# Attention's transposes moved from TensorE to transposing DMAs on 16-bit halves

## The diff under test

From block 1 on (the attention of 18 of the 24 tiles) the two groups of transposes of each tile are gone from TensorE. In their place ScalarE copies the lower and the upper 16 bits of the float32 values into two planes of a buffer of 16-bit integers (`halves`, `x_halves`), one DMA with a transpose turns both planes (128 x 1024 elements of 2 bytes), and ScalarE writes the turned planes back interleaved (`join`, `x_join`). For x, ScalarE then makes `xT_hi` from the joined values and VectorE `xT_lo`, both now reading SBUF. The new buffers lie over ones that are free then. Attention's steps and the routing's dot products stand at other sites in these blocks; block 0, and the prologue before it, keep their transposes. The loads of routing weights are issued after block 0's loads and not ahead of them, and the loads of q, k and v are ordered among the turning DMAs.

```diff
+ATTENTION_STEPS = ("scores", "exp", "halves", "sum", "join", "values", "scaled", "x_halves", "x_join", "x_low")
+ATTENTION = attention_at((3, 5, 7, 7, 10, 11, 11, 13, 17, 18), (7, 8, 12, 11, 16, 17, 18, 19, 23, 24),
+                         (13, 14, 18, 17, 22, 23, 24, 25, 28, 30))
-ATTENTION = []
-for _j, _b in enumerate((5, 13, 21)):
-    ATTENTION += [(_b, "scores", _j), (_b + 1, "exp", _j), (_b + 4, "probs", _j), (_b + 4, "sum", _j),
-                  (_b + 6, "values", _j), (_b + 8, "x", _j)]
-DOTS = (4, 5, 6, 6, 7, 8, 8, 10, 10, 11, 12, 14, 14, 15, 16, 16, 18, 18, 19, 20, 22, 22, 23, 24, 24, 26, 26)
+DOTS = (4, 5, 5, 6, 8, 9, 10, 10, 12, 13, 14, 14, 15, 16, 16, 18, 19, 20, 20, 21, 22, 22, 24, 25, 26, 26, 27)
...
+            def turn_halves(B, j):
+                sp.wait_ge(halves_done, 2 * dma_tile(B, j) + 2)
+                wait(sp, joined, 2 * dma_tile(B, j))
+                carry(sp)
+                sp.dma_start_transpose(halvesT[:, :, :].rearrange("p t (h q) -> p (t h) q", q=P),
+                                       halves[:, :, :].rearrange("p t n -> p (t n)")).then_inc(halves_turned, 16)
...
             def run(B):
+                if by_dma(B) and not is_last(B):
+                    following_qk(B, 0)
+                    for n in range(BT):
+                        store(B - 1, n)
+                    turn_halves(B, 0)
+                    following_qk(B, 1)
+                    following_v(B, 0)
+                    turn_halves(B, 1)
+                    turn_x_halves(B, 0)
+                    following_qk(B, 2)
+                    following_v(B, 1)
+                    turn_halves(B, 2)
+                    turn_x_halves(B, 1)
+                    following_v(B, 2)
+                    turn_x_halves(B, 2)
...
+                elif step == "halves":
+                    act.wait_ge(exp_done, T + 1)
+                    act.wait_ge(v_full, T)
+                    wait(act, halves_turned, 16 * dma_tile(B, j))
+                    both = probs[:, par_of(half, j), :, :, :].rearrange("p h a k -> p (h a k)").bitcast(U16).rearrange(
+                        "p (n t) -> p n t", t=2)
+                    for t in range(2):
+                        act.activation(halves[:, t, :], both[:, :, t], ACT.Copy).then_inc(halves_done, 1)
+                elif step == "join":
+                    act.wait_ge(halves_turned, 16 * (dma_tile(B, j) + 1))
+                    both = probsT[:, :, :].rearrange("p h q -> p (h q)").bitcast(U16).rearrange("p (n t) -> p n t", t=2)
+                    for t in range(2):
+                        act.activation(both[:, :, t], halvesT[:, t, :], ACT.Copy).then_inc(joined, 1)
...
+                elif step == "x_join":
+                    D3 = dma_tile(B, j)
+                    act.wait_ge(x_halves_turned, 16 * (D3 + 1))
+                    wait(act, h_full, FT * B)
+                    raw = xT_raw[:, 1 - half, :, j * P:(j + 1) * P]
+                    both = raw.bitcast(U16).rearrange("p c (n t) -> p c n t", t=2)
+                    for t in range(2):
+                        act.activation(both[:, :, :, t], x_halvesT[:, t, :].rearrange("p (c n) -> p c n", n=P),
+                                       ACT.Copy).then_inc(x_joined, 1)
+                    act.wait_ge(x_joined, 2 * D3 + 2)
+                    act.activation(xT_hi[:, 1 - half, :, j * P:(j + 1) * P], raw, ACT.Copy).then_inc(xhi_done, 1)
...
+                elif step == "x_low":
+                    dve.wait_ge(xhi_done, T + 1)
+                    c = slice(j * P, (j + 1) * P)
+                    dve.tensor_tensor(xT_lo[:, 1 - half, :, c], xT_raw[:, 1 - half, :, c],
+                                      xT_hi[:, 1 - half, :, c].bitcast(F32), ALU.subtract).then_inc(xlo_done, 1)
```

More of the change, by code:

```diff
@@ L25 @@
 I32 = mybir.dt.int32
+U16 = mybir.dt.uint16
 ALU = mybir.AluOpType
@@ L36, with attention_at @@
 NOWHERE = 1.0e6
-DMA_SCRATCH = 4096
-ATTENTION = []
+DMA_SCRATCH = 2048
+ATTENTION_FIRST = []
 for _j, _b in enumerate((5, 13, 21)):
-    ATTENTION += [(_b, "scores", _j), (_b + 1, "exp", _j), (_b + 4, "probs", _j), (_b + 4, "sum", _j),
-                  (_b + 6, "values", _j), (_b + 8, "x", _j)]
-DOTS = (4, 5, 6, 6, 7, 8, 8, 10, 10, 11, 12, 14, 14, 15, 16, 16, 18, 18, 19, 20, 22, 22, 23, 24, 24, 26, 26)
+    ATTENTION_FIRST += [(_b, "scores", _j), (_b + 1, "exp", _j), (_b + 4, "probs", _j), (_b + 4, "sum", _j),
+                        (_b + 6, "values", _j), (_b + 8, "x", _j)]
+ATTENTION_STEPS = ("scores", "exp", "halves", "sum", "join", "values", "scaled", "x_halves", "x_join", "x_low")
+def attention_at(*sites):
+    return [(site, step, j) for j, of_tile in enumerate(sites) for step, site in zip(ATTENTION_STEPS, of_tile)]
+ATTENTION = attention_at((3, 5, 7, 7, 10, 11, 11, 13, 17, 18), (7, 8, 12, 11, 16, 17, 18, 19, 23, 24),
+                         (13, 14, 18, 17, 22, 23, 24, 25, 28, 30))
+DOTS = (4, 5, 5, 6, 8, 9, 10, 10, 12, 13, 14, 14, 15, 16, 16, 18, 19, 20, 20, 21, 22, 22, 24, 25, 26, 26, 27)
 DOTS_LAST = (4, 4, 5, 5, 6, 6, 7, 7, 8, 8, 9, 9, 10, 10, 11, 11, 12, 12, 13, 13, 14, 14, 15, 15, 16, 16, 17)
@@ L67, in steps_of @@
     out = {}
-    for site, step, j in sorted((ATTENTION if attention else []) + ((ROUTER if attention else ROUTER_LAST) if router else [])):
+    for site, step, j in sorted((ATTENTION if attention and router else ATTENTION_FIRST if attention else []) + ((ROUTER if attention else ROUTER_LAST) if router else [])):
         out.setdefault(site, []).append((step, j))
@@ L115, in sb @@
                 size *= n
-            size = (size * (2 if dt == BF16 else 4) + 31) // 32 * 32
+            size = (size * (2 if dt in (BF16, U16) else 4) + 31) // 32 * 32
             where = at[0] if offset is None else offset
@@ L133, in program @@
         xT_hi = sb("xT_hi", [P, 2, DC, BN], F32R)
+        O_XT_LO = at[0]
         xT_lo = sb("xT_lo", [P, 2, DC, BN], F32R)
+        xT_raw = sb("xT_raw", [P, 2, DC, BN], offset=O_XT_LO)
         O_RING = at[0]
@@ L151, in program @@
         probs = sb("probs", [P, 2, HP, 2, WIN])
+        O_PROBST = at[0]
         probsT = sb("probsT", [P, HP, P])
+        O_XSB = at[0]
         x_sb = sb("x_sb", [P, HP, 2, HD])
         O_IDENT = at[0]
+        halvesT = sb("halvesT", [P, 2, HP * P], U16)
+        x_halves = sb("x_halves", [P, 2, HP * 2 * HD], U16)
         ident = sb("ident", [P, P])
@@ L197, in program @@
         assert at_pre[0] <= O_QKV, at_pre[0]
+        halves = sb("halves", [P, 2, HP * 2 * WIN], U16, offset=O_PROBST)
+        x_halvesT = sb("x_halvesT", [P, 2, HP * P], U16, offset=O_XSB)
         in_raw = sb("in_raw", [P, DC, F], offset=O_IN_LO)
@@ L283, in program @@
         sum_done = sem("sum_done")
+        halves_done = sem("halves_done")
+        halves_turned = sem("halves_turned")
+        joined = sem("joined")
+        x_halves_done = sem("x_halves_done")
+        x_halves_turned = sem("x_halves_turned")
+        x_joined = sem("x_joined")
+        xlo_done = sem("xlo_done")
         rsum_done = sem("rsum_done")
@@ L396, in x_bank, with by_dma, dma_tile @@
             return (h_ps[:, 0, :], h_ps[:, 1, :], s_ps[:, 0, :])[j] if is_first(B) else turn[:, 0, :]
+        def by_dma(B):
+            return B >= 1
+        def dma_tile(B, j):
+            return BT * (B - 1) + j
         def wait_probs_turned(eng, B, j):
@@ L401, in wait_probs_turned @@
                 wait(eng, first_full, j + 1)
+            elif by_dma(B):
+                eng.wait_ge(halves_done, 2 * dma_tile(B, j) + 2)
             else:
@@ L408, in wait_x_turned @@
                 wait(eng, first_x_full, j + 1)
+            elif by_dma(B):
+                eng.wait_ge(x_joined, 2 * dma_tile(B, j) + 2)
             else:
@@ L415, in wait_probs_taken @@
                 wait(eng, first_free, j + 1)
+            elif by_dma(B):
+                eng.wait_ge(joined, 2 * dma_tile(B, j) + 2)
             else:
@@ L507, in store, with turn_x_halves, following_qk, following_v @@
                 sp.dma_start(out[rows, :], x1[:, j, :]).then_inc(x1_st[j], 16)
+            def turn_halves(B, j):
[4 more added lines that the diff above has]
+                                       halves[:, :, :].rearrange("p t n -> p (t n)")).then_inc(halves_turned, 16)
+            def turn_x_halves(B, j):
+                sp.wait_ge(x_halves_done, 2 * dma_tile(B, j) + 2)
+                carry(sp)
+                sp.dma_start_transpose(x_halvesT[:, :, :].rearrange("p t (h q) -> p (t h) q", q=P),
+                                       x_halves[:, :, :].rearrange("p t n -> p (t n)")).then_inc(x_halves_turned, 16)
+            def following_qk(B, j):
+                T = tile_of(B, j)
+                if T < NT - 1:
+                    sp.wait_ge(s_full, T + 1)
+                    load_qk(T + 1, flat(q_sb), flat(k_sb), qk_ld)
+            def following_v(B, j):
+                T = tile_of(B, j)
+                if T < NT - 1:
+                    sp.wait_ge(v_full, T + 1)
```

(53 more changed lines are left out.)

## The computation

```
# attention: 4 x 8 heads, 768 tokens, head size 64; chunks of 32 queries
for c in range(S // 32):
    k_full = concat([mem_k (8 rows), k[c*32-16 : c*32+40]])      # 64 keys per chunk
    scores = q_c @ k_full.T / 8
    a = exp(scores - max(scores)); a = a / (sum(a) + 1e-9)
    out[c] = a @ v_full
# x is out as 3072 tokens x 512
h = x @ w_in                    # 512 x 2048
x = (h * cos(h)) @ w_out        # 2048 x 512
# then for every token: skip score, argmax expert of 8, gate, and
# x + gate * (relu(x @ w1[e]) @ w2[e]) where the skip score is positive
```

## Baseline

| | before |
|---|---|
| time, median of 3 | 814.84 us (814.66 to 816.37) |
| profiled execution: its own time, its span | 816.44 us, 814.8 us |
| TensorE busy, share of the span | 800.5 us, 98% |
| VectorE busy | 608.3 us, 75% |
| ScalarE busy | 467.8 us, 57% |
| GpSimd busy | 75.6 us, 9% |
| granted TensorE clock, mean | 0.997 |
| DMA | 96.15 MB, mean 118 GB/s |

### Its profile

One profiled execution on the slowest core, in us unless ns is written; L12 is line 12 of the kernel. 1 busy time (PEld: TensorE's weight loads), 2 busy tenths in 40 slices (PEclk: granted clock), 3 DMA queues, 4 the chain that ended last, 5 costly groups with the idle time before them and its releaser, 6 DMA issues. The chain is left out here.

```text
span 814.8 us, 18268 instructions
## 1 busy us (share of the span) xinstructions
PE 800.5 (98%) x7362; PEld 708.6 (87%) x7362; DVE 608.3 (75%) x1378; ACT 467.8 (57%) x824; POOL 75.6 (9%) x96
## 2 busy tenths in 40 slices
PE   7999999999999999999999999999999999999997
PEld 4888888898888888888888888889988889999996
DVE  4677868868886887688778868877965887855563
ACT  3778665565556666655665565565465655553441
POOL 1100000020001000100100010001021422222000
PEclk9999999999999999999999999999999999999999
DMA  7972032204121420322032204202207597556300
GB/s 276 389 240 66 27 118 65 66 27 144 66 66 20 158 72 27 104 80 66 27 117 69 74 17 144 66 1 94 89 1 253 195 399 301 199 181 251 123 15 28
DMA packets 43005, 96.15 MB, mean 118 GB/s; under 512 B 9503, under 2 KB 9503, under 8 KB 42784
## 3 DMA queue, kind: packets, MB, share of 16 engines
q1 hardware_dynamic: 39424, 88.59, 31.4%
q0 software_dynamic: 3488, 6.30, 2.3%
HBM read 80.52 MB, written 17.00 MB: 120 GB/s over the span
## 5 line engine op out<-in xcount | busy, mean ns | idle before, releaser
L899 PE MATMUL h_ps<-xT_hi,in_hi 128*128 128x384 f32 x512 | 179.8, 351 | 0.1
L899 PE MATMUL h_ps<-xT_hi,in_lo 128*128 128x384 f32 x512 | 172.7, 337 | 0.0
L899 PE MATMUL h_ps<-xT_lo,in_hi 128*128 128x384 f32 x512 | 172.0, 336 | 0.0
L913 PE MATMUL y_ps<-out_hi,g_lo 128*128 128x512 f32 x384 | 151.8, 395 | 0.0
L913 PE MATMUL y_ps<-out_lo,g_hi 128*128 128x512 f32 x384 | 151.4, 394 | 0.0
L913 PE MATMUL y_ps<-out_hi,g_hi 128*128 128x512 f32 x384 | 150.3, 391 | 0.3 <-DVE g_lo L1476 0.3
L1384 DVE CUSTOM_DVE_ANT_0 products<-x,w_rep 128x512 bf16<-128x512 f32 x189 | 129.9, 687 | 2.4
L1164 ACT ACTIVATE us<-h_ps 128x384 f32<-128x384 f32 x128 | 62.3, 486 | 109.7 <-PE h_ps L899 108.8
L1188 ACT ACTIVATE us<-us 128x384 f32<-128x384 f32 x128 | 67.3, 526 | 90.9 <-DVE us L1472 90.5
L899 PEld LDWEIGHTS h_ps<-xT_hi,in_hi 128*128 128x128 f32 x512 | 96.2, 188 | 5.0 <-DVE xT_lo L1364 0.3
L899 PEld LDWEIGHTS h_ps<-xT_lo,in_hi 128*128 128x128 f32 x512 | 96.4, 188 | 2.1
(11 more groups left out here) (209 smaller groups left out, 1310.3 us busy)
## 6 DMA issues: line engine op xcount, KB each, us to landing
raw_b<-w SPq DMA_DIRECT2D x32, 512.0 KB, 6.4
raw_a<-w SPq DMA_DIRECT2D x32, 512.0 KB, 6.9
k_sb<-qk SPq DMA_DIRECT2D x22, 512.0 KB, 4.6
v_sb<-v SPq DMA_DIRECT2D x22, 512.0 KB, 3.9
x_mid<-x SPq DMA_DIRECT2D x24, 256.0 KB, 5.0
out<-x SPq DMA_DIRECT2D x24, 256.0 KB, 5.3
q_sb<-qk SPq DMA_DIRECT2D x22, 256.0 KB, 3.3
in_raw<-w_in SPq DMA_DIRECT2D x4, 1024.0 KB, 7.4
```

Of the source, the lines that this page charges most:

```text
L899: last = pe.matmul(h_ps[:, f % 2, 0:BN], w[:, dc, f * P:(f + 1) * P], x[:, half, dc, :], start=(n == 0), stop=(n == 3 * DC - 1))
L913: last = pe.matmul(y_ps[:, j, :], g[:, f % RING, j * P:(j + 1) * P], w[:, f, :], start=(f == 0 and n == 0), stop=(f == FT - 1 and n == 2))
```

## Timing with the edit

Change in run time: +0.33%.

The changed kernel takes 818.05 us (median of 5 runs, 817.46 to 819.02) against 814.84 us before; the ratio is 1.0033, with a 95% interval from 1.0019 to 1.0047. It is slower by 3.2 us, where 801 us had been forecast. The profiled execution took 818.75 us, with a span of 817.1 us.

What follows compares the result with a forecast made beforehand. TensorE was taken to bound blocks 1 to 6. Removed transposes (13.7 us) and about 2 us of re-entry save 15.7 us, giving 799 us; 2 us of stall make it 801 us, range 797 to 820.

Steps and rivals of the forecast that it cites:

- TensorE bounds the kernel, and what leaves its queue shortens it: Blocks 1 to 6: TensorE busy throughout, so removing transposes saves time if ScalarE, VectorE and the DMAs deliver in time.
- 15.7 us had been estimated: Saving on TensorE: 18 x (0.35 + 0.41) = 13.7 us for the transpose groups, plus about 2 us of re-entry.
- re-entry: First matmul after a transpose group takes some 0.1 us more than its neighbours; about 2 us saved in all.
- ScalarE's total rises to about three quarters and is off the path: ScalarE's added copies, 12 us per block of about 80 us, raise it from 58% to some 74%, off-path on average.
- 0.58 us per half copy: Per tile on ScalarE, one copy goes and eight half copies come: 7 x 0.58 = 4.1 us added.
- An allowance of 0.3 us of stall per block, 2 us in all: Steps 14 to 19: g_hi comes about as late as its matmul can bear; stall raises 799 to 801 us.
- the join with the landing of its DMA: Tightest places, steps 7 to 10 and 25 to 28, leave the turning DMA about 5.4 us; a plain store takes 5.0.
- That ScalarE would be late out of an exponential: Steps 14 to 19: exponential with table loads, probabilities join and x join follow one another, making g_hi tight.
- A slower kernel by a DMA that lands in 10 us: ScalarE waits at joins, TensorE starves some 4 us several times per block: about 830 us; chance of slower overall 0.26.

## Afterwards

### Why the prediction was wrong

The main cause: in the blocks of the changed kernel TensorE stood idle for 17.3 us that it did not idle there before, 14.1 of them in 18 waits of 0.26 to 1.04 us ahead of the products with v, until ScalarE had joined the turned probabilities. That is 1.9 us more than the 15.4 us that the transposes had cost; the measured loss is 3.2 us, by the interval 1.5 to 3.8. With the products moved one site later the kernel took 805.4 us; with the two smaller waits (1.8 us for the low part of x at the starts of blocks, 1.4 us for keys) taken away as well it took 800.9 us, a ratio of 0.9829 to the kernel before for 1.0033, which is 0.0204 x 815 = 16.6 us, about the idle time that went.

- **TensorE bounds the kernel, and what leaves its queue shortens it: right.** With only one of four transposes per group left, and nothing in their place, a block took 1.37 us less. With all of them gone, and the waits too, a block took 2.57 us less, 15.4 us over six blocks, where 15.7 us had been estimated from the starts of the matmuls. By the medians that kernel gained 14.4 us (815.3 to 800.9), by the interval 12.4 to 15.5. The estimate's parts fit less well than their sum: 0.1 us of re-entry after each of 36 groups is 3.6 us and not the 2 us that was put, which would have made a saving of 17.3 us. That the sum came out so near is in part luck.
- **ScalarE's total rises to about three quarters and is off the path: right as an average, and the average misled.** In the window from 260 to 340 us it is busy for 61.3 of 80 us (46.6 before), and for 63.4 in the kernel of 800.9 us. The estimate of 0.58 us per half copy was low for the join: an interleaved write of 512 16-bit values took 0.776 us, an interleaved read 0.626 us.
- **An allowance of 0.3 us of stall per block, 2 us in all, placed where ScalarE hands g_hi (the high part of the activation) to the down matmuls: this is the step that failed.** The stall was 17.3 us, 2.9 us per block, and at other places: 1.04, 1.04 and 0.26 us ahead of the products with v, and 0.3 us for the low part of x at the start of a block and some 0.2 us for keys, which the prediction had put at nothing. The down matmuls, for which the allowance was made, waited no longer than before (0.3 us once), also in the kernel of 800.9 us. The prediction compared the join with the landing of its DMA, and g_hi with its matmul, but not the end of the join with the moment when TensorE comes to what the join feeds. ScalarE copies h first and then joins (0.8 us from the start of the one to that of the other, and 1.4 us): the products come 2.3 us after the first copy starts, and TensorE's down matmuls in between take 2.1 us. In the kernel before, the single copy of the probabilities stood one site earlier, ahead of the copies of h, and ended at 216.91 us; the products came at 218.77, so there had been 1.9 us of room, and the prediction did not ask what became of it. The order of the steps and the time of the down matmuls stood in the table and the trace of before; the length of the join did not, and was under-estimated by some 0.4 us (2 x 0.776 for 2 x 0.58). With the join put back ahead of the copies of h the kernel took 809.4 us.
- **That ScalarE would be late out of an exponential: seen, and charged to the wrong consumer.** The exponential of the next tile stands right before the join in two tiles of three. Moved behind it in one of them, that wait fell from 1.04 to 0.26 us and the kernel took 814.6 us. By the Trainium skill (ScalarE: Activation LUTs, What ACT_TABLE_LOAD costs) a switch to another table takes about 1283 ns for the load and about 1380 ns of drain, 2.66 us in all. The trace agrees on the load, 1.28 us for each, two per exponential, and shows no drain beside it: the exponential starts 0.01 us after its load ends.
- **A slower kernel by a DMA that lands in 10 us: did not happen.** The turned probabilities landed a median 2.7 us after the issue, and no instruction of ScalarE waited for them, not even with the join moved one site earlier (809.4 us). "Issue the DMA early, do compute, wait on its semaphore late" says the Trainium skill (DMA: Bandwidth & Descriptors, Rules for kernel authors), and the trace agrees for these transfers. The kernel became slower by another way than the one that the prediction named. That 818 us lies inside its range of 797 to 820 is luck: the late DMA was the only way to a slower kernel that it described.
- **The new steps and the order of loads alone: neutral.** With all transposes on TensorE at the new steps the kernel took 815.5 us, ratio 1.0007 (0.9997 to 1.0017). With x alone by DMA it took 812.4 us: that part gains; the part of the probabilities, as placed, loses some 5 us (ratios 1.0033 and 0.9970).

What stays open: with x alone turned by DMA the gain is some 1.2 us smaller than the x transposes' price less the waits, and no run says why. That the second tile's wait of a block comes from its exponential too is inferred from the first tile, where it was tested.

### What to carry to other kernels

When work is moved off the bounding engine, compare for every hand-over the end of the producer, counted from the event that releases both engines, with the moment at which the bounding engine comes to the consumer; an engine that is idle for a quarter of the time can still end 1 us too late, as at two of three here. In an in-order queue count what stands directly ahead of the producer, table loads first. Here 18 waits of at most 1 us ate a gain of 15 us, and moving the consumer one site later, where the bounding engine has other work, took them all away.

### What the runs showed of the hardware that I had not expected

- A transposing DMA of 128 x 1024 elements of 2 bytes from SBUF to SBUF landed in a median 2.7 us (5.7 us at most), faster than the plain 256 KB store at 5.8 us in the same kernel. Those of x landed in a median 3.0 us. The issue occupies SyncE's queue for a median 1.24 us, against 0.33 to 0.58 us for the plain loads between 190 and 230 us of the same kernel.
- ScalarE's copies of 16-bit values within SBUF took 0.626 us for 512 values read with a stride of two and 0.776 us for the same number written with a stride of two. The float32 copy of 512 from PSUM took 0.579 us. No run has the 16-bit copy without a stride, so how much of this the stride costs is not shown.
- The number of DMA packets doubled (43,005 to 81,022) and the packets of the loads, stores and turning DMAs rose from 31.4% to 39.5% of the DMA engines' time; in the kernel of 800.9 us, which has the same transfers, TensorE waits for a DMA for only 0.2 us between 95 and 600 us.
